# Seven-product block multiply of an MLP: output sums written back into PSUM, and the first block pair done as eight plain products

**Trace summary.** The page is one execution under the profiler, slowest core; times in us unless marked ns, Lnnn a source line. Parts: engine busy times, 40 slices in busy tenths (PEclk is TensorE's granted clock), DMA queues, the critical chain, the costliest instruction groups (busy, mean ns, idle before and its releaser), DMA issues.

```text
span 1079.3 us, 17071 instructions
## 1 busy us (share of the span) xinstructions
PE 1038.1 (96%) x5740; PEld 891.8 (83%) x5740; DVE 746.2 (69%) x1253; ACT 463.6 (43%) x1014; POOL 722.5 (67%) x639
## 2 busy tenths in 40 slices
PE   5999999997999999999999999999999999999998
PEld 4887878666898978889768987888889988899887
DVE  5899977688677585776866648646487654875554
ACT  5777767224334443343424334432354323444221
POOL 6577886766777587785856557936569566696550
PEclk9999999998999999999999999999999999999999
DMA  8666765210222212213122221212222322123211
GB/s 237 185 185 186 207 208 152 89 47 1 78 77 60 59 49 72 76 59 108 59 59 59 60 59 40 84 48 65 59 59 65 125 66 60 59 79 117 61 38 59
DMA packets 35899, 94.81 MB, mean 88 GB/s; under 512 B 4274, under 2 KB 4276, under 8 KB 35560
## 3 DMA queue, kind: packets, MB, share of 16 engines
q1 hardware_dynamic: 35736, 93.44, 29.4%
q10 hardware_dynamic: 80, 0.29, 0.1%
HBM read 77.21 MB, written 4.72 MB: 76 GB/s over the span
## 4 chain that ended last, share of the span: by engine, by line
PE 70%; POOL 14%; DVE 8%; issue 3%; DMA 2%; ACT 1%; SPq 1%; POOLq 0%; ACTq 0%; DVEq 0%
PE banks_ps L691 29%; PE banks_ps L594 25%; POOL w_lo L734 4%; DVE h_lo L681 3%; PE banks_ps L431 3%; PE banks_ps L300 3%; PE banks_ps L1440 2%; PE banks_ps L380 2%; POOL w_lo L744 2%; PE banks_ps L1461 2%; DVE in_lo L813 1%; POOL q_pair L1057 1%; PE banks_ps L769 1%; POOL t_tmp L800 1%; PE banks_ps L853 1%
## 5 line engine op out<-in xcount | busy, mean ns | idle before, releaser
L744 POOL TENSOR_TENSOR w_lo<-w_raw,w_hi 128x512 fp32r<-128x512 f32 x96 | 123.9, 1307 | 211.0 <-ACT w_hi L740 210.2
L691 PE MATMUL banks_ps<-w_hi,h_hi 128*128 128x512 f32 x576 | 230.4, 400 | 12.7 <-DVE x_flat L699 10.3
L594 PE MATMUL banks_ps<-in_hi,w_hi 128*128 128x384 f32 x672 | 230.0, 342 | 5.6 <-issue 2.8
L594 PE MATMUL banks_ps<-in_lo,w_hi 128*128 128x384 f32 x672 | 228.3, 340 | 0.0
L594 PE MATMUL banks_ps<-in_hi,w_lo 128*128 128x384 f32 x672 | 228.1, 340 | 0.0
L691 PE MATMUL banks_ps<-w_hi,h_lo 128*128 128x512 f32 x576 | 227.4, 395 | 0.0
L691 PE MATMUL banks_ps<-w_lo,h_hi 128*128 128x512 f32 x576 | 227.2, 395 | 0.0
L699 DVE TENSOR_TENSOR x_flat<-banks_ps,x_flat 128x512 f32<-128x512 f32 x144 | 98.5, 688 | 169.8 <-PE banks_ps L691 169.8
L681 DVE SCALAR_TENSOR_TENSOR h_lo<-sum_u,h_hi 128x384 fp32r<-128x384 f32 x144 | 147.7, 1038 | 2.4
L691 PEld LDWEIGHTS banks_ps<-w_hi,h_hi 128*128 128x128 f32 x576 | 108.3, 188 | 42.7 <-DVE x_flat L699 13.3
L594 PEld LDWEIGHTS banks_ps<-in_hi,w_hi 128*128 128x128 f32 x672 | 127.1, 189 | 7.8 <-issue 6.2
(11 more groups left out here) (141 smaller groups left out, 1729.7 us busy)
## 6 DMA issues: line engine op xcount, KB each, us to landing
raw<-kq SPq DMA_DIRECT2D x32, 576.0 KB, 5.3
w_raw<-w1a SPq DMA_DIRECT2D x24, 512.0 KB, 3.6
w_raw<-w2a SPq DMA_DIRECT2D x48, 256.0 KB, 2.8
w_raw<-w1b SPq DMA_DIRECT2D x24, 512.0 KB, 3.6
w_raw<-w2b SPq DMA_DIRECT2D x48, 256.0 KB, 2.7
v_sb<-v_tiles SPq DMA_DIRECT2D x16, 320.0 KB, 3.8
q_mask<-q_pair SPq DMA_DIRECT2D x32, 144.0 KB, 3.2
x_flat<-x_raw SPq DMA_DIRECT2D x8, 512.0 KB, 7.0
```

The lines of the kernel that those rows point to most:

```text
L594: mm = nc.tensor.matmul(dst, w[:, q % 2, a, kd, :], x[:, b, kd, :], start=kd == 0 and w is w1_hi and x is in_hi, stop=kd == KH - 1 and w i ...
L691: m = nc.tensor.matmul(psum[F2_BANK + i % RING][:, :], a[:, s, P * i:P * i + P], b[:, s, :], start=s == 0 and a is h_hi and b is w2_hi, st ...
L744: nc.gpsimd.tensor_tensor(w2_lo[:, t % 4, :], w2_raw[:, t % 2, :], w2_hi[:, t % 4, :].bitcast(F32), ALU.subtract).then_inc(w2_lo_done, 1)
```

**Timings so far.**

- median of three runs: 1116.62 us
- lowest, highest: 1081.94, 1127.94 us
- profiled execution, its own time: 1081.33 us
- its span: 1079.3 us
- granted TensorE clock, mean: 0.994
- TensorE matmul busy: 1038.1 us, 96%
- VectorE busy: 746.2 us, 69%
- GpSimd busy: 722.5 us, 67%
- ScalarE busy: 463.6 us, 43%

**Computes.**

```python
x = attn_out.transpose(0, 2, 1, 3).reshape(B, S, H * D)      # (4, 576, 512)
# first block
mixed = np.real(np.fft.fft(np.fft.fft(x, axis=1), axis=2))
u = x + mixed
un = (u - mean(u)) / np.sqrt(var(u) + 1e-06)
x = u + np.maximum(un @ w_ch1, 0.0) @ w_ch2                  # (512, 2048), (2048, 512)
# second block
u = x + (x.transpose(0, 2, 1) @ U @ V).transpose(0, 2, 1)    # rank 32
y = u + np.maximum(u @ w_ch1, 0.0) @ w_ch2                   # its own weights
```

**Patch.** Every one of the seven products has a bank of its own: P1, P6 and P7 use the three banks that `pe_f2` uses too, and the waits of `pe_pair` and `pe_f2` on each other's readers follow from that. The output sums c22, c21, c11 and c12 are written back into the PSUM bank of the product that they read, and ScalarE's h_hi and VectorE's h_lo read them there; in the kernel before they were written to SBUF. The very first pair of the run is not computed with seven products of sums and differences but with eight plain ones, two added up in each of four banks, so it needs no sums of weights or inputs. Its first two input blocks are split in the Fourier stage, the low parts by GpSimd, and the differences of input blocks are made for the second pair on, beside the first pair.

```diff
-        sum_c22 = sb("sum_c22", [P, HN])
...
         A11, A12, A22, S1, S2, S3, S4 = range(7)
         B11, B21, B22, T1, T2, T3, T4 = range(7)
 
-        RING_BANKS = (0, 5, 4, 6)
+        A21, B12 = S1, T4
+
+        P1, P6, P5, P7, P4, P2, P3 = range(7)
+        PRODUCT_BANK = (1, 2, 0, 3, 5, 4, 6)
+        PLAIN_BANK = (0, 5, 4, 6)
         F2_BANK = 1
-        P1, P6, P5, P7, P4, P2, P3 = range(7)
 
         def product_bank(q, n):
-            return psum[RING_BANKS[(7 * q + n) % 4]][:, 0:HN]
+            return psum[PRODUCT_BANK[n]][:, 0:HN]
 
         def wait_product(eng, q, n):
             eng.wait_ge(product, 7 * q + n + 1)
 
-        def wait_bank_read(pe, q, n):
-            pe.wait_ge((p1_done, u2_done, c22_done, u3_done, c21_done, c11_done, c12_done)[n], q + 1)
-
-        def pe_product(pe, q, n, a, b):
-            m = 7 * q + n - 4
-            if m >= 0:
-                wait_bank_read(pe, *divmod(m, 7))
-            dst = product_bank(q, n)
-            for kd in range(KH):
-                for w, x in ((w1_hi, in_hi), (w1_hi, in_lo), (w1_lo, in_hi)):
-                    mm = nc.tensor.matmul(dst, w[:, q % 2, a, kd, :], x[:, b, kd, :],
-                                          start=kd == 0 and w is w1_hi and x is in_hi,
-                                          stop=kd == KH - 1 and w is w1_lo)
-            mm.then_inc(product, 1)
+        def in_count(C, n):
+            return 7 * C + n + 1 if C == 0 and n < B22 else 7 * C + n + 2
+
+        def pe_product(pe, q, parts, dst, step):
+            for n, (a, b) in enumerate(parts):
+                for kd in range(KH):
+                    for w, x in ((w1_hi, in_hi), (w1_hi, in_lo), (w1_lo, in_hi)):
+                        mm = nc.tensor.matmul(dst, w[:, q % 2, a, kd, :], x[:, b, kd, :],
+                                              start=n + kd == 0 and w is w1_hi and x is in_hi,
+                                              stop=n + 1 == len(parts) and kd == KH - 1 and w is w1_lo)
+            mm.then_inc(product, step)
+
+        def pe_plain_pair(pe):
+            pe.wait_ge(w1_lo_done, 3)
+            pe.wait_ge(in_lo_done, 2)
+            pe_product(pe, 0, ((A11, B11), (A12, B21)), psum[PLAIN_BANK[0]][:, 0:HN], 1)
+            pe.wait_ge(u_low_done, NF - 1)
+            pe_product(pe, 0, ((A21, B11), (A22, B21)), psum[PLAIN_BANK[1]][:, 0:HN], 1)
+            pe.wait_ge(u_low_done, NF)
+            pe.wait_ge(odd_copied, NF)
+            pe.wait_ge(in_lo_done, 4)
+            pe_product(pe, 0, ((A11, B12), (A12, B22)), psum[PLAIN_BANK[2]][:, 0:HN], 1)
+            pe_product(pe, 0, ((A21, B12), (A22, B22)), psum[PLAIN_BANK[3]][:, 0:HN], 4)
 
         def pe_pair(pe, q, between):
-            C = q // (2 * PER_CHUNK)
-            fresh = q % (2 * PER_CHUNK) == 0
+            C, G, r = q // (2 * PER_CHUNK), q // 2, q % 2
+            fresh = q == 1 or C and q % (2 * PER_CHUNK) == 0
+
+            def product(n, a, b):
+                pe_product(pe, q, ((a, b),), product_bank(q, n), 1)
...
             pe.wait_ge(w1_lo_done, 3 * q + 1)
             if fresh:
-                pe.wait_ge(in_lo_done, 7 * C + B11 + 1)
-            pe_product(pe, q, P1, A11, B11)
+                pe.wait_ge(in_lo_done, in_count(C, B22))
+            if r == 0:
+                pe.wait_ge(x_added, CT * (G - 1) + 4)
+            elif q > 1:
+                pe.wait_ge(p1_done, q - 1)
+            product(P1, A11, B11)
             pe.wait_ge(w1_lo_done, 3 * q + 3)
             if fresh:
-                pe.wait_ge(in_lo_done, 7 * C + T2 + 1)
-            if q == 0:
-                pe.wait_ge(u_low_done, NF)
-                pe.wait_ge(odd_copied, NF)
-            pe_product(pe, q, P6, S2, T2)
+                pe.wait_ge(in_lo_done, in_count(C, T2))
+            if r == 0:
+                pe.wait_ge(x_added, CT * (G - 1) + 5)
+            elif q > 1:
+                pe.wait_ge(u2_done, q - 1)
+            product(P6, S2, T2)
             between(0)
-            pe_product(pe, q, P5, S1, T1)
+            pe.wait_ge(h_lo_done, 4 * q - 3)
+            product(P5, S1, T1)
             if fresh:
-                pe.wait_ge(in_lo_done, 7 * C + T3 + 1)
-            pe_product(pe, q, P7, S3, T3)
+                pe.wait_ge(in_lo_done, in_count(C, T3))
+            if r == 0:
+                pe.wait_ge(x_added, CT * G)
+            elif q > 1:
+                pe.wait_ge(u3_done, q - 1)
+            product(P7, S3, T3)
             between(1)
             if fresh:
-                pe.wait_ge(in_lo_done, 7 * C + T4 + 1)
-            pe_product(pe, q, P4, A22, T4)
-            pe_product(pe, q, P2, A12, B21)
+                pe.wait_ge(in_lo_done, in_count(C, T4))
+            pe.wait_ge(h_lo_done, 4 * q - 2)
+            product(P4, A22, T4)
+            pe.wait_ge(h_lo_done, 4 * q - 1)
+            product(P2, A12, B21)
             between(2)
-            pe_product(pe, q, P3, S4, B22)
+            pe.wait_ge(h_lo_done, 4 * q)
+            product(P3, S4, B22)
...
         def dve_c22(dve, q):
-            dve.wait_ge(u3_done, q + 1)
-            nc.vector.tensor_tensor(sum_c22[:, :], sum_u3[:, :], product_bank(q, P5), ALU.add).then_inc(c22_done, 1)
+            dve.wait_ge(u3_done, q)
+            bank = product_bank(q, P5)
+            nc.vector.tensor_tensor(bank, sum_u3[:, :], bank, ALU.add).then_inc(c22_done, 1)
 
...
         def hidden(q, n):
-            i, j = ((1, 1), (1, 0), (0, 0), (0, 1))[n]
-            src = (sum_c22, sum_u3, sum_u2, sum_u4)[n]
-            return src[:, :], (slice(0, P), 2 * (q % 2) + i, slice(HN * j, HN * j + HN))
+            i, j = (((1, 1), (1, 0), (0, 0), (0, 1)) if q else ((0, 0), (1, 0), (0, 1), (1, 1)))[n]
+            src = product_bank(q, (P5, P4, P2, P3)[n]) if q else psum[PLAIN_BANK[n]][:, 0:HN]
+            return src, (slice(0, P), 2 * (q % 2) + i, slice(HN * j, HN * j + HN))
 
         def act_h_hi(act, q, n):
-            act.wait_ge((c22_done, c21_done, c11_done, c12_done)[n], q + 1)
+            if q:
+                act.wait_ge((c22_done, c21_done, c11_done, c12_done)[n], q)
+            else:
+                act.wait_ge(product, (1, 2, 3, 7)[n])
...
         def pe_f2(pe, G, i, r):
-            if r == 0 and CT * G + i >= RING:
+            if r == 0 and i < RING:
+                pe.wait_ge((p1_done, u2_done, u3_done)[i], 2 * G + 1)
+            elif r == 0:
...
+        def act_first_b12(act):
+            act.wait_ge(xT_done, CT)
+            nc.scalar.activation(in_hi[:, B12, :, :], block_of_xT(0, 1), ACT.Copy).then_inc(in_hi_done, 1)
+
+        def dve_first_b12(dve):
+            dve.wait_ge(in_lo_done, 2)
+            dve.wait_ge(in_hi_done, 3)
+            nc.vector.tensor_tensor(in_lo[:, B12, :, :], block_of_xT(0, 1), in_hi[:, B12, :, :].bitcast(F32),
+                                    ALU.subtract).then_inc(in_lo_done, 1)
+
+        def pool_first_lo(pool, n):
+            pool.wait_ge(in_hi_done, n + 1)
+            nc.gpsimd.tensor_tensor(in_lo[:, n, :, :], in_part(n), in_hi[:, n, :, :].bitcast(F32), ALU.subtract
                                     ).then_inc(in_lo_done, 1)
...
-                pool_w1_sums(pool, 0)
                 for n in range(3):
                     pool_w1_lo(pool, 0, n)
                 pool_w1_sums(pool, 1)
@@ -1112,14 +1164,14 @@
                             pool_w1_lo(pool, 1, n)
                         pool_rstd(pool, 1)
                     for n in range(FPG * g, FPG * (g + 1)):
-                        if n == NF - 1:
-                            pool_t(pool, 0, 0)
 
                         pool.wait_ge(add_step, n + 1)
                         pool.wait_ge(odd_copied, n + 1)
                         u = x_flat[:, n, DH:D]
                         nc.gpsimd.tensor_tensor(u, odd_copy[:, n % 2, ::-1], u, ALU.add).then_inc(u_high_done, 1)
-                for n in range(1, 4):
+                        if n in (NF - 4, NF - 3):
+                            pool_first_lo(pool, n - NF + 4)
+                for n in range(4):
                     pool_t(pool, 0, n)
...
+                        if g and j - 5 in (B11, B21):
+                            act_in_hi(act, 0, j - 5)
...
-                for n in range(7):
-                    act_in_hi(act, 0, n)
+                act_first_b12(act)
+                act_in_hi(act, 0, B22)
 
                 for G in range(GROUPS):
                     k, g, normed, more = next_tiles(G)
                     later = more and g == PER_CHUNK - 1
                     q = 2 * G
-                    act_w2_hi(act, 4 * G)
-                    act_p1(act, q)
-                    act_w2_hi(act, 4 * G + 1)
                     if G == 0:
                         act.wait_ge(u_high_done, NF)
-                    if later:
-                        act_in_transposed(act, k + RING)
-                        act_in_transposed(act, k + RING + 1)
-                    act_h_hi(act, q, 0)
-                    act_h_hi(act, q, 1)
```

(129 more changed lines are left out.)

**Estimate beforehand.** The prediction took TensorE to bound the MLP stage; minus 9 us at the first pair and minus 3 in the steady part gave minus 12: 1069 us for the profiled execution, 1104 from the median of 1116.62, range 1068 to 1122.

**Effect.** New time over old: 0.9842, so faster.

The kernel with the change took 1065.8 us, the median of four runs (1064.79 to 1066.63). The ratio to the kernel before is 0.9842, 95% interval 0.9819 to 0.9866: 1.6% faster, inside the band of 2%, where 0.989 was forecast. The 1104 us of the forecast started from that median; for the profiled execution it was 1069. The measured 1065.8 lies 2 us under the range, which began at 1068, because the change gained more than the 12 us forecast: 15.0 between the two profiles, 17 by the ratio.

The account below looks back on a forecast made before the run.

Parts of the forecast that it names:

- the band of 2%: Whole kernel: time within 2% of the kernel before, chance 0.75; faster by over 2% 0.20, slower by over 2% 0.05.
- term for the first pair: From the Fourier stage's end to the second product: that product starts near 270 instead of 279.03, minus 9 us.
- term for the steady part: Later pairs: h_lo drops from 1042 ns to about 554, TensorE's waits for x_flat shorten, 3 us back.
- The banks bring nothing: MLP stage: the four-bank ring costs nothing today; a bank for each product removes no wait that the rows show.
- waits for x_flat: TensorE ahead of the second product: 10.3 of 12.7 us idle waits for x_flat additions; 3 us expected back.
- 15 us of products and 2 us of waits: First pair: fifteen products from 252.8 us on, plus 2 us for low parts of two input blocks and differences.
- The strongest way to the other side: Pairs wait for h_lo and x_flat before overwriting banks: 0.6 us in 47 pairs, 28 us lost, 1133 us.

**Why the prediction was right in direction and wrong in where the time came from.**

The main cause: VectorE's h_lo (the low part of the hidden layer), which had both inputs in SBUF, was held up by GpSimd's work in SBUF, and with its source in PSUM it isn't. With separate banks and the output sums in PSUM, and the first pair as before, the kernel took 0.9888 of its time; with separate banks alone 1.0009; with the rest of the change but the sums in SBUF 1.0002. With most of GpSimd's work left out, sums in SBUF and sums in PSUM gave the same stretch behind the first group, 765.36 and 765.40 us, where with its whole work they gave 783.47 and 771.21.

The sum, 12 us, came near the 15.0 between the profiles by luck: its term for the first pair was twice too large (9 us for 4.2) and its term for the steady part four times too small (3 us for 12.5).

**The banks bring nothing: right.** The prediction said that no wait on the ring of four banks showed in the profile, and that separate banks would remove none. The ratio of 1.0009 (0.9986 to 1.0031) shows it.

**The steady part, forecast as 3 us: the mechanism was there, but mis-sized by four times; it gave 12.5.** The 12.5 us are, behind the first group: waits for x_flat 10.3 to 4.2 us, for h_lo 2.4 to none, for the copies of transposed inputs 2.0 to none, and TensorE's busy time 765.6 to 763.5. The prediction counted only the first of these four, and that one at 3 us for 6.1. The waits for h_lo stood in the same row as those for x_flat and were given nothing. Why TensorE's busy time fell by 2.1 us no run took apart; it goes with the waits, for with most of GpSimd's work left out and the sums still in SBUF it was 762.2.

For the waits for x_flat the prediction took h_lo's mean, 1042 ns, against 554 for an addition that reads PSUM, 0.5 us off each, and let the late additions to x_flat come 1 us sooner. A mean was the wrong number. h_lo took 543 to 2311 ns. Long ones stood in nearly every group (two took 3.31 us at 311, 343, 413 and 443 us) and mostly cost nothing. They cost time at the five changes to the next chunk of tokens, where GpSimd makes the differences of input blocks and in_lo and x_flat come next in VectorE's queue: five of TensorE's six waits for x_flat, 1.7 us each, and all five for h_lo stood there. VectorE before the change, 374 to 391 us (start, us, what):

```profile
375.67 1.13 DVE L681 SCALAR_TENSOR_TENSOR h_lo<-sum_c,h_hi 128x384 fp32r<-128x384 f32 x1
...
377.19 2.30 DVE L681 SCALAR_TENSOR_TENSOR h_lo<-sum_u,h_hi 128x384 fp32r<-128x384 f32 x1
...
379.88 3.86 DVE L681 SCALAR_TENSOR_TENSOR h_lo<-sum_u,h_hi 128x384 fp32r<-128x384 f32 x2
383.67 2.68 DVE L813 TENSOR_TENSOR in_lo<-xT,in_hi 128x768 fp32r<-128x768 f32 x3
...
387.14 0.68 DVE L699 TENSOR_TENSOR x_flat<-banks_ps,x_flat 128x512 f32<-128x512 f32 x1
```

and GpSimd in the same stretch:

```profile
374.39 2.00 POOL L734 TENSOR_TENSOR w_lo<-w_raw,w_hi 128x512 fp32r<-128x512 f32 x2
376.33 2.74 POOL L734 TENSOR_TENSOR w_lo<-s_tmp,w_hi 128x1024 fp32r<-128x1024 f32 x1
379.04 2.17 POOL L800 TENSOR_TENSOR t_tmp<-xT 128x768 f32<-128x768 f32 x1
381.28 2.05 POOL L800 TENSOR_TENSOR t_tmp<-xT,t_tmp 128x768 f32<-128x768 f32 x1
```

Read side by side, the long h_lo end 0.4 us behind the end of a GpSimd instruction: the first at 376.80 behind w_lo's 376.39, the second at 379.49 behind the next w_lo's 379.07, and the last at 383.74 behind t_tmp's 383.33. The four take 7.3 us. After the change, the same place:

```profile
372.43 0.56 DVE L713 SCALAR_TENSOR_TENSOR h_lo<-banks_ps,h_hi 128x384 fp32r<-128x384 f32 x1
...
373.37 0.55 DVE L713 SCALAR_TENSOR_TENSOR h_lo<-banks_ps,h_hi 128x384 fp32r<-128x384 f32 x1
...
374.43 1.21 DVE L713 SCALAR_TENSOR_TENSOR h_lo<-banks_ps,h_hi 128x384 fp32r<-128x384 f32 x2
375.81 5.72 DVE L850 TENSOR_TENSOR in_lo<-xT,in_hi 128x768 fp32r<-128x768 f32 x3 [0.17 <-ACT in_hi L846]
...
382.32 0.68 DVE L733 TENSOR_TENSOR x_flat<-banks_ps,x_flat 128x512 f32<-128x512 f32 x1
```

```profile
375.47 1.85 POOL L835 TENSOR_TENSOR t_tmp<-xT 128x768 f32<-128x768 f32 x1
377.40 2.45 POOL L835 TENSOR_TENSOR t_tmp<-xT,t_tmp 128x768 f32<-128x768 f32 x1
```

The four h_lo take 2.3 us, 5.0 less. But VectorE now comes to in_lo while GpSimd makes t_tmp, and in_lo too has both inputs in SBUF: three of them take 5.72 us instead of 2.68, and 3.0 of the 5.0 us go back. TensorE's wait for x_flat at such a place fell from 1.7 us to 0.8, not to zero. The sixth wait for x_flat, 1.9 us at 558 us, stood behind two corrections of v_split that take 4.8 us in both kernels, and fell to 0.2; no run took that one apart.

The Trainium skill (SBUF — State Buffer, on the two separate sides of SBUF) states that VectorE and GpSimd share a pair of SBUF ports, that a VectorE instruction with two SBUF inputs and a GpSimd instruction that reads SBUF take it by an exclusive lock, and that the other blocks for the whole instruction. The trace agrees: h_lo with both inputs in SBUF 543 to 2311 ns, with one of them in PSUM 541 to 559.

**The first pair, forecast as 9 us: the shortening came, but mis-sized; it gave 4.2, and only together with the sums in PSUM.** The prediction had eight plain products start at once behind the Fourier stage, with no sums or differences to wait for. Three steps of the sum were off:

- The Fourier stage's last matmuls were put at 252.8 us. That is only where the chain of waits leaves TensorE for another engine; TensorE's own last matmul of that stage ended at 254.72. From there to the second product (the MLP's product with w2) it was 24.3 us, not 26.2.
- From there to the second product, 15 us of products and 2 us of waits were forecast; it took 18.3, of which 16.7 was TensorE's busy time and 1.7 waits. Fifteen products at 1.06 us (84 matmuls in 14.79 us) are 15.8. This stretch gained 5.8 us: 3.9 of idle time, and 1.9 of busy time, though it has one product more. The rows of the clock go with that: before, behind an idle of 2.75 us, the first three products ran at a granted clock of 0.50 (257.5 to 266.8 us); after, no wait was longer than 0.65 us and the clock stayed at 1.00.
- The second product behind it took 18.45 us instead of 16.80. The prediction saw no wait there. ScalarE's program after the change shows it:

```profile
275.22 0.63 ACT L775 ACTIVATE w_hi<-w_raw 128x512 fp32r<-128x512 f32 x1 [1.21 <-DMA w_raw<-w2a]
275.76 0.92 ACT L764 ACTIVATE w_hi<-w_raw 128x512 fp32r<-128x512 f32 x2
276.58 1.04 ACT L764 ACTIVATE w_hi<-s_tmp 128x1024 fp32r<-128x1024 f32 x1
277.53 0.85 ACT L708 ACTIVATE h_hi<-banks_ps 128x384 fp32r<-128x384 f32 x2
```

TensorE now comes to the second product some 6 us sooner after the Fourier stage, while h_hi stands in ScalarE's queue behind a load of w2 and three copies of w1 for the next pair. With those three copies moved behind h_hi, and nothing else, the product took 16.8 us and TensorE's wait for h_lo was gone. With the output sums back in SBUF and the plain first pair kept, the product took 22.9 us, with a wait of 4.3 us for h_lo, and the kernel took 1.0002 of the time before: the plain first pair alone gained nothing.

**The rest.** The Fourier stage ended 1.69 us later in the profile after. It is not a steady effect of the plain first pair: two more kernels that have it ended the stage at 252.56 and 254.95 (254.72 before). The first load of the run took 8.06 us in this profile and 4.88 in that of before; that this is the cause is not shown. The strongest way to the other side, pairs that wait for h_lo or x_flat before they overwrite a bank, at 28 us, didn't come: after the first pair TensorE has no wait ahead of a first product that the profile puts down to either.

**What to carry to other kernels.**

Don't price an instruction of VectorE with two inputs in SBUF by its mean while GpSimd is busy: look at its shortest and longest, at what GpSimd does beside the long ones, and at which of them someone waits for. Count every wait in the row that the change can shorten. Leaving a sum in PSUM took its reader out of that conflict here, but look at what stands next in VectorE's queue with both inputs in SBUF, for a part of the conflict moved there. When an engine is brought forward, look through the queues of those that feed its next stage: work placed by the old schedule, such as copies for a later pair, is then in the way. And read the end of a stage from the engine's own rows, not from where the chain leaves it.

**What the runs showed that I had not expected.**

An instruction of VectorE with two SBUF inputs can take over four times as long beside GpSimd (h_lo, 543 to 2311 ns), and a part of such a conflict can move to the next one: in_lo's median went from 945 to 2337 ns when h_lo no longer read its sum from SBUF. Two parts of a change can be worth nothing and 12 us alone and 17 together (1.0002, 0.9888 and 0.9842 of 1082 us), since the second product behind the plain first pair took 22.9 us with the sums in SBUF and 18.45 with them in PSUM. And a wait can cost TensorE more than its length: with the sums in SBUF, 4.3 us of idle time were followed by 2 us at a granted clock of 0.50.
